# Masks by selection, shorter low halves and a mean moved to GpSimd in an attention and two-layer MoE kernel

## What was changed

GpSimd masks the two diagonal blocks of bias by a selection on the index instead of adding a mask tile. The low halves of the second kind's queries are made for 320 columns, without the padding of the tail tile; for this the tail queries of odd heads are laid first in their array. The squares of SoLU are taken as (sum - 1024 x)^2 from the plain sum, which the variance divides out again, and the negative mean is made by GpSimd instead of VectorE.

```diff
--- before.py
+++ after.py
@@ -164,6 +164,13 @@
 
 def scales_slot(u):
     return BASE[u + 1] + 2
+
+
+def query_at(tile, e):
+
+    if tile == NQ - 1:
+        return 0 if e else CUT
+    return (tile - 2 + e) * P
 
 
 def buffer_of(load):
@@ -716,7 +723,7 @@
                 p = buffer_of(load)
                 pool.wait_ge(*behind)
                 pool.wait_ge(qk_hi_done, load + 1)
-                q_rows = (slice(DH, P), slice(0, QW[c]))
+                q_rows = (slice(DH, P), slice(0, CUT) if FIRST_KIND[u] else slice(e * TAIL, e * TAIL + CUT + TAIL))
                 k_cols = slice(QW[c], QW[c] + KN[c])
                 pool.tensor_tensor(qk_hi[p][q_rows], qk_raw[p][q_rows], qk_hi[p][q_rows].bitcast(F32),
                                    ALU.subtract).then_inc(q_lo_done, 1)
@@ -756,8 +763,10 @@
 
             def variance(t):
                 p = t % 2
+                pool.wait_ge(solu_done, t + 1)
+                pool.tensor_scalar(neg_mu[:, p:p + 1], solu_sum[:, p:p + 1], -1.0 / F1, None, ALU.mult).then_inc(mu_done, 1)
                 pool.wait_ge(sq_done, t + 1)
-                pool.tensor_scalar(var_eps[:, :], sq_sum[:, p:p + 1], 1.0 / F1, 1e-6, ALU.mult, ALU.add).then_inc(var_done, 1)
+                pool.tensor_scalar(var_eps[:, :], sq_sum[:, p:p + 1], 1.0 / F1 ** 3, 1e-6, ALU.mult, ALU.add).then_inc(var_done, 1)
                 pool.wait_ge(var_done, t + 1)
                 pool.tensor_tensor(rstd[:, p:p + 1], var_eps[:, :], minus_half[:, :], ALU.pow).then_inc(rstd_done, 1)
                 return rstd_done, t + 1
@@ -785,7 +794,8 @@
                 else:
                     blocks = bias[e][0][:, :].rearrange("p (j c) -> p j c", c=P)
                     masked, plain_ = blocks[:, 2:5:2, :], blocks[:, 3:5, :]
-                pool.tensor_tensor(masked, plain_, mask[:, :].unsqueeze(1).broadcast_to([P, 2, P]), ALU.add).then_inc(bias_masked, 1)
+                pool.affine_select(out=masked, in_=plain_, compare_op=ALU.is_ge, fill=MASKED, base=0,
+                                   pattern=[[0, 2], [-1, P]], channel_multiplier=1).then_inc(bias_masked, 1)
                 return bias_masked, load_of(u, e) + 1
 
             def mask_bias_tail(u):
@@ -864,6 +874,8 @@
                                          start=False, stop=True)
                         continue
                     p = buffer_of(load_of(u, part if e is None else e))
+                    if not c:
+                        q_at = query_at(tile, part if e is None else e)
                     q = qk_hi[p][:, q_at:q_at + P]
                     for lo_, hi_ in [(0, w)] if w <= BANK else [(0, w // 2), (w // 2, w)]:
                         ps = psum[:, at + lo_:at + hi_]
@@ -1230,11 +1242,10 @@
                 dve.scalar_tensor_tensor(out=es[:, :], in0=h_of(t), scalar=rden1[:, 0:1], in1=es[:, :],
                                          op0=ALU.mult, op1=ALU.mult,
                                          accum_out=solu_sum[:, p:p + 1]).then_inc(solu_done, 1)
-                dve.wait_ge(solu_done, t + 1)
-                dve.tensor_scalar(neg_mu[:, p:p + 1], solu_sum[:, p:p + 1], -1.0 / F1, None, ALU.mult).then_inc(mu_done, 1)
 
             def norm(t):
                 p = t % 2
+                dve.wait_ge(mu_done, t + 1)
                 dve.wait_ge(rstd_done, t + 1)
                 dve.tensor_scalar(es[:, :], es[:, :], neg_mu[:, p:p + 1], rstd[:, p:p + 1],
                                   ALU.add, ALU.mult).then_inc(ln_done, 1)
@@ -1409,8 +1420,8 @@
 
             def square(t):
                 p = t % 2
-                sc.wait_ge(mu_done, t + 1)
-                sc.activation(squares[:, :], es[:, :], ACT.Square, bias=neg_mu[:, p:p + 1],
+                sc.wait_ge(solu_done, t + 1)
+                sc.activation(squares[:, :], es[:, :], ACT.Square, scale=-float(F1), bias=solu_sum[:, p:p + 1],
                               accum_out=sq_sum[:, p:p + 1]).then_inc(sq_done, 1)
 
             def copy_ln(t, part):
@@ -1525,7 +1536,8 @@
         plain[:, e, :, 2] = kT[e:HEADS:2, :, :CUT]
 
     first = np.concatenate([qT[:, :, :CUT], kT[:, :, :CUT]], axis=2)
-    second = np.concatenate([qT[:, :, CUT:cut], tails, kT], axis=2)
+    second = np.stack([np.concatenate([tails[h], qT[h, :, CUT:cut], kT[h]] if h % 2 else
+                                      [qT[h, :, CUT:cut], tails[h], kT[h]], axis=1) for h in range(NH)])
 
     def twice(x):
 
```

## The program it belongs to

```python
# attention: B, H, S, D = 4, 8, 576, 64
scores = scale * np.matmul(q, k.transpose(0, 1, 3, 2))
cum = np.cumsum(np.maximum(s, 0.0), axis=-1)
bias = -(cum[:, :, :, None] - cum[:, :, None, :])
scores = np.where(causal, -1000000000.0, scores + np.minimum(bias, 0.0))
scores = scores - np.max(scores, axis=-1, keepdims=True)
attn = np.exp(scores)
attn = attn / (np.sum(attn, axis=-1, keepdims=True) + 1e-09)
x = np.matmul(attn, v)            # then reshaped to 2304 tokens x 512
# first layer, 512 -> 1024 -> 512
h = x @ w_in
e = np.exp(h - h_max)
sm = e / (np.sum(e, axis=-1, keepdims=True) + 1e-09)
solu = h * sm
mu = np.mean(solu, axis=-1, keepdims=True)
var = np.mean((solu - mu) ** 2, axis=-1, keepdims=True)
x = ((solu - mu) / np.sqrt(var + 1e-06) * g_ln) @ w_out
# second layer, 512 -> 2048 -> 512
h = x @ w_in2
return (h * np.clip(h + 3.0, 0.0, 6.0) / 6.0) @ w_out2
```

## The kernel as it stood

| | |
|---|---|
| time, median of three | 854.55 us (854.15 to 856.1) |
| profiled execution | 853.66 us, span 851.5 us |
| TensorE matmuls busy | 815.1 us, 96% |
| VectorE busy | 436.6 us, 51% |
| ScalarE busy | 404.5 us, 48% |
| GpSimd busy | 331.3 us, 39% |

### Profiler output for the unedited kernel

How to read it: one execution, slowest core, us unless ns; L and a number is a source line. 1 busy time by engine, 2 the same in 40 slices (tenths; PEclk the granted TensorE clock), 3 DMA queues, 4 the chain that set the end, 5 groups by cost and what they waited for, 6 DMA issues and landing times.

```text
span 851.5 us, 13617 instructions
## 1 busy us (share of the span) xinstructions
PE 815.1 (96%) x4804; PEld 736.3 (86%) x4804; DVE 436.6 (51%) x1060; ACT 404.5 (48%) x889; POOL 331.3 (39%) x436
## 2 busy tenths in 40 slices
PE   7778799999999999999999999999999999999998
PEld 6667689898999989889799999999999999999996
DVE  6777787678777787765542222322322222222222
ACT  5767866677766776652322533222222222222222
POOL 5877886489665886621753520000000000000000
PEclk9999799999999999999999999999999999999999
DMA  7765544344433433404031301001000001000000
GB/s 265 218 182 163 149 122 131 91 145 134 134 112 92 136 122 111 129 9 149 1 99 46 103 1 38 1 1 38 0 1 38 1 1 38 1 0 23 15 1 37
DMA packets 42162, 65.52 MB, mean 77 GB/s; under 512 B 4912, under 2 KB 23856, under 8 KB 42096
## 3 DMA queue, kind: packets, MB, share of 16 engines
q1 hardware_dynamic: 42096, 64.66, 24.5%
HBM read 59.85 MB, written 4.79 MB: 76 GB/s over the span
## 4 chain that ended last, share of the span: by engine, by line
PE 83%; DVE 6%; ACT 5%; POOL 3%; issue 3%; DMA 0%; SPq 0%; DVEq 0%; POOLq 0%; ACTq 0%
PE psum L954 10%; PE psum L994 9%; PE psum L1018 8%; PE psum L1016 8%; PE psum L1017 8%; PE psum L1034 8%; PE psum L1035 8%; PE psum L1033 8%; PE psum L921 5%; PE psum L888 4%; PE psum L871 2%; PE psum L872 2%; PE psum L973 2%; ACT prob L1352 2%; ACT p_hi L1375 1%
## 5 line engine op out<-in xcount | busy, mean ns | idle before, releaser
L1304 DVE SCALAR_TENSOR_TENSOR act<-act,psum 128x384 f32<-128x384 f32 x96 | 53.1, 553 | 283.1 <-ACT act L1465 283.1
L1465 ACT ACTIVATE act<-psum,three 128x384 f32<-128x384 f32 x96 | 55.9, 582 | 284.9 <-PE psum L1018 284.9
L1018 PE MATMUL psum<-x_hi,w_lo 128*128 128x384 f32 x384 | 129.5, 337 | 0.0
L1016 PE MATMUL psum<-x_hi,w_hi 128*128 128x384 f32 x384 | 129.4, 337 | 0.0
L1017 PE MATMUL psum<-x_lo,w_hi 128*128 128x384 f32 x384 | 129.0, 336 | 0.0
L1035 PE MATMUL psum<-w_hi,g_lo 128*128 128x512 f32 x282 | 111.5, 396 | 0.0
L1034 PE MATMUL psum<-w_lo,g_hi 128*128 128x512 f32 x282 | 111.4, 395 | 0.0
L1033 PE MATMUL psum<-w_hi,g_hi 128*128 128x512 f32 x282 | 109.7, 389 | 0.0
L1375 ACT ACTIVATE p_hi<-psum 128x384 fp32r<-128x384 f32 (+1 forms) x120 | 58.6, 502 | 75.5 <-PE psum L888 43.2
L1352 ACT ACTIVATE prob<-prob,nmax 128x128 f32<-128x128 f32 (+4 forms) x144 | 83.5, 581 | 22.8 <-DVE nmax L1147 22.3
L1165 DVE TENSOR_TENSOR p_lo<-psum,p_hi 128x384 fp32r<-128x384 f32 (+1 forms) x120 | 67.2, 571 | 38.7 <-ACT p_hi L1375 38.3
(11 more groups left out here) (119 smaller groups left out, 1853.7 us busy)
## 6 DMA issues: line engine op xcount, KB each, us to landing
qk_raw<-qk SPq DMA_DIRECT2D x32, 480.0 KB, 3.4
bias<-cum_dram SPq DMA_DIRECT2D x88, 128.0 KB, 3.5
qk_raw<-qk SPq DMA_DIRECT2D x24, 256.0 KB, 2.7
v_raw<-v_rows SPq DMA_DIRECT2D x32, 160.0 KB, 2.5
bias_tail<-cum_dram SPq DMA_DIRECT2D x32, 144.0 KB, 3.8
w_raw<-w_in SPq DMA_DIRECT2D x16, 256.0 KB, 3.1
w_raw<-w_out SPq DMA_DIRECT2D x16, 256.0 KB, 4.1
out<-out_sb SPq DMA_DIRECT2D x5, 768.0 KB, 3.5
```

What stands on the lines that cost most here:

```text
L1016: pe.matmul(ps, w2_hi[f][:, cols], xh, start=(c_ == 0), stop=False)
L1018: last = pe.matmul(ps, w2_lo[f][:, cols], xh, start=False, stop=(c_ == NC - 1))
```

## Expected

The prediction took TensorE to bound the kernel, with 83% of the chain on its matmuls and 3% on GpSimd. Relieving GpSimd (1 to 2 us) and the SoLU part (0 to 1 us) summed to about 2 us less: 852.3 us, range 847 to 856.

## Timing with the edit

New time over old: 0.9984, so close to no change.

| | before | after |
|---|---|---|
| median of 22 runs each, us | 854.99 | 854.08 |
| lowest to highest, us | 852.96 to 857.55 | 852.48 to 855.64 |
| profiled execution, us (span) | 853.66 (851.5) | 853.19 (851.0) |

The ratio is 0.9984, with a 95% interval from 0.9976 to 0.9992: 0.16% faster, about 1.4 us by the ratio and 0.9 us between the medians. The forecast was 852.3 us. Much of the spread within a kernel goes with the granted clock of the execution: of the 22 runs of the changed kernel the four with a mean clock of 0.990 or more took 852.48 to 853.19 us, the four with 0.984 or less 854.91 to 855.64.

A forecast was written before the change was run, and what follows sets the result against it.

The forecast's parts named there:

- within 0.2%: Whole kernel: the forecast's case that the time stays within 0.2% of the kernel before; chance 0.32.
- likeliest case: Whole kernel: the forecast's case that the changed kernel is faster; chance 0.52, against 0.16 for slower.
- Sizes of the operations: On GpSimd: selection 0.4 to 0.59 us instead of 0.76 for each of 56 masks; 32 low halves about 0.13 us less each.
- 15 to 20 us less of GpSimd's 331, of which 25 lie on the chain, gives 1 to 2 us: GpSimd's masks and low halves: less busy time there was to take 1 to 2 us off the kernel's end.
- That part gives 0 to 1 us: SoLU part, 18 tiles: squares no longer wait for VectorE's mean, 0.27 us each, mostly hidden; 0 to 1 us at the end.
- where GpSimd waits for the squares anyway: SoLU part: 18 tiny means of about 0.2 us added on GpSimd were to fall into its wait for the squares.
- The second layer after 430 us has nearly no idle TensorE and the change doesn't touch it: After 430 us: nothing to win; apart from the clock, only TensorE's about 31 us of idle time before 430 us.
- The other side, a stretch at the low clock: Earlier GpSimd work shifts TensorE's gaps, another stretch falls to the low clock: 857 us; slower had chance 0.16.
- The 6 us put as lost between 85 and 106 us: Between 85 and 106 us: granted clock 0.7 loses some 6 us of work, which may be recovered in part or fall again.

## Review

### Why the prediction was right, and by what it was only nearly so

The forecast was 2 us less, 852.3 us in a range of 847 to 856; measured were 854.08 us against 854.99, 0.9 to 1.4 us less. Direction and range held, and the measured 0.16% falls into the "within 0.2%" to which the forecast gave 0.32, not into its likeliest case. The sum behind it was one term for relieving GpSimd, 1 to 2 us, and one for the SoLU part, 0 to 1 us. The first measured nothing; the second measured about 1 us, from a cause that the forecast didn't have. That the total fell into the range is luck as far as the mechanism goes.

**Sizes of the operations: right.** The selection was put at 0.4 to 0.59 us and took 0.440; the low halves were to lose 0.13 us each and lost 0.144; the whole was to be 15 to 20 us less on GpSimd and was 18.8. The Trainium skill, GPSIMD Engine Reference, section Engine selection, says that GpSimd is about half as fast as VectorE with two inputs and near line rate with one; the trace agrees in kind on GpSimd's side, with 760 ns for the addition of two tiles and 440 for the selection on one; it has no VectorE row of the same work.

**"15 to 20 us less of GpSimd's 331, of which 25 lie on the chain, gives 1 to 2 us": this step failed.** It priced a share of the chain as if shortening the work on it shortened the chain. With the selection and the shorter low halves alone the kernel took 855.05 us against 855.09, ratio 1.000 (0.999 to 1.001). GpSimd's share of the chain did go from 3% to 0%, but VectorE's and ScalarE's took its place at once, and GpSimd's idle time grew by 17 us in three groups. That GpSimd's time isn't free in general was shown by making every mask twice in the kernel before: 40 us more on GpSimd, 20.6 us more in all, over half of it as TensorE's longer busy time at a lower clock (12.2 us). Adding 22 us to the changed kernel by making each selection twice, back to about the old load, cost only 1.4 us, though GpSimd's share of the chain then was 12%. The kernel before stood where GpSimd's load costs little; where the steep part begins, between 334 and 371 us of load, was not measured.

**"That part gives 0 to 1 us" (the SoLU part): right in size, wrong in cause.** It was counted as 18 loops of sum, squares and variance each shorter by a share of 0.27 us. The squares did start 0.18 us earlier, but from the product to the norm a tile took 4.52 us before and 4.47 after, and the last one 3.13 and 3.39. The main cause of the measured gain is one collision at 437 us. There VectorE makes the low half of the gate from two tiles in SBUF while GpSimd subtracts two tiles of weights. Before, GpSimd was 0.14 us ahead, VectorE's instruction took 1.56 us instead of 0.55, and TensorE waited 1.0 us for what came next. The forecast had put the mean where GpSimd waits for the squares anyway; the mean was done before the squares in only 6 of 18 tiles, and in the last the squares were done 0.85 us before. So there the mean on GpSimd (0.23 us) puts GpSimd's work later, VectorE is first by 0.05 us, and the wait is gone: the time from the last exponential of the first layer to the end is 423.0 us instead of 423.9. Adding nothing to the kernel before but one useless 0.23 us instruction on GpSimd at that place made that last stretch 423.1 us and gave 854.21 us against 855.07 in the median (interval of the ratio 0.998 to 1.0002, so the total alone doesn't prove it). In 13 kernels' traces, one each, the stretch was 423.9 to 424.4 us in the six where VectorE's instruction was held up and 423.0 to 423.4 in the seven where it wasn't; left out is one whose squares were made to wait for GpSimd. The change is faster by the shift that it brings there, not by the work it saves. The Trainium skill, SBUF — State Buffer, section SBUF: two separate sides, states that the two engines share a port pair as an exclusive lock, which a VectorE instruction with two inputs in SBUF contends for with a GpSimd instruction that reads SBUF, and that whichever starts first holds it for its whole instruction while the other blocks. The traces agree: the loser's extra time is what was left of the winner's instruction, to within 0.2 us.

**"The second layer after 430 us has nearly no idle TensorE and the change doesn't touch it": this failed too.** The forecast looked for all of the gain before 430 us. In the traces that part came out 0.4 us longer (the last exponential starts at 428.03 us instead of 427.59), and the only microsecond with a known cause lies behind it, at 437 us, in the last tile of the first layer, whose work runs on under the second.

**The other side, a stretch at the low clock: not seen as a loss.** The granted clock in 60 to 150 us was 0.92 before and 0.92 after, and TensorE spent 17 us at 1.2 GHz before 430 us in either trace. The 6 us put as lost between 85 and 106 us are 5.1 by the trace, 10.2 us at half the clock. But much of the spread between runs of one kernel goes with the clock: 852.48 to 853.19 us in the four runs of the changed kernel with the highest mean clock, 854.91 to 855.64 in the four with the lowest.

**What the prediction did not see: the small additions.** Leaving out the 50 additions of 1e-9 to sums that are at least 1 brought the changed kernel to 848.5 us, ratio to before 0.9929 (0.9915 to 0.9942). They are VectorE instructions of 0.15 us in a serial stretch, each with a wait on a semaphore behind it, and GpSimd's subtractions held some up for over 1 us. The forecast looked at GpSimd's large rows and passed over VectorE's short ones; in the one trace taken, 2.1 of 3.1 us saved lie between 120 and 428 us, where TensorE had been idle for only 8.3 us and now was for 6.8.

**Open.** The selection alone took 856.68 us, 1.9 us more than before, and with the low halves besides nothing of it was left. Making GpSimd's first subtraction of weights wait for VectorE's scan at 9 us took it to 855.9 us, so some 0.8 us of the loss seems to go with that, though the intervals overlap; the rest lies in the stretch up to 120 us, where traces of different kernels differ by up to 3 us, and one trace of each doesn't settle it. Likewise the 5.6 us of the additions is measured (4.7 by the ratios), but its split between their own time, the holds, the semaphore waits that went with them and a higher mean clock (about 1 us, an estimate) isn't.

### What to carry to other kernels

A share of the critical chain is what an engine holds now, not what the kernel gives back when you relieve it; before cutting an engine's work, add to it and remove from it and see whether its load costs anything where you stand; look at the granted clock of each such run too, for it can be half of the answer. Where a change brings about 1 us in a kernel whose VectorE and GpSimd both work in SBUF, compare stretch by stretch and look for a single instruction that is two or three times its usual length: a useless 0.2 us instruction is the test for a lucky shift, and a wait that fixes the order is a sounder way to keep it. And look for tiny instructions in serial stretches that compute nothing, as an added 1e-9 to a sum of at least 1: here they were worth four times the whole change or more.

### What the hardware showed that I had not expected

- Some VectorE instructions on SBUF are held up by a GpSimd instruction already running: 0.15 us additions of four columns took 1.18 and 1.30 us, a scan of 1.34 us took 2.22 and 2.38, a 0.55 us low half took 1.56. Others are not: in the changed kernel eleven additions of one column and fourteen reciprocals of the sums began under a GpSimd instruction and none took over 0.2 us. VectorE's two subtractions of 512 columns with one input in PSUM were not: after, they ran under GpSimd's subtraction and took 1.28 us together, against 1.27 before.
- The loss goes both ways: GpSimd's subtraction of 1.27 us took 2.28 when the scan was 0.13 us ahead of it.
- A mean of 0.23 us put between two engines cost ten microseconds in all (864.55 us), 1.3 us more in front of each tile's squares, when the consumer had to wait for it behind GpSimd's queue.
- With more load on GpSimd TensorE's clock was lower: with every mask made twice it was at 1.2 GHz for 41 us before 430 us, instead of 17.
